# Order of a pair's seven up products: the three that read x itself first, the four that read sums of x behind them

## The edit

The product `S4`, whose x factor is the block (1, 1) of x itself, moves from the sixth place to the third; `S2`, `S1` and `S3` each move back by one. Each product keeps its half bank. `READ_BY` gives for each place which of the previous pair's four combines must be over before the bank is written again. The counts of finished products for which VectorE's first and second combine wait grow from 3 to 4 and from 5 to 6.

```diff
-        PRODUCTS = ((A11, (0, 0), ps_b[:, 0:HT]), (A12, (1, 0), ps_h[:, 0, 0:HT]), (S2, T2, ps_h[:, 0, HT:]),
-                    (S1, T1, ps_h[:, 1, 0:HT]), (S3, T3, ps_h[:, 1, HT:]), (S4, (1, 1), ps_s[:, 0:HT]),
+        PRODUCTS = ((A11, (0, 0), ps_b[:, 0:HT]), (A12, (1, 0), ps_h[:, 0, 0:HT]), (S4, (1, 1), ps_s[:, 0:HT]),
+                    (S2, T2, ps_h[:, 0, HT:]), (S1, T1, ps_h[:, 1, 0:HT]), (S3, T3, ps_h[:, 1, HT:]),
                     (A22, T4, ps_s[:, HT:]))
+        READ_BY = (0, 1, 3, 1, 4, 4, 3)
...
-                        pe.wait_ge(combined, 4 * t - (3 if i < 3 else 0 if i < 5 else 1))
+                        pe.wait_ge(combined, 4 * (t - 1) + READ_BY[i])
...
-                dve.wait_ge(m_done, 7 * t + 3)
+                dve.wait_ge(m_done, 7 * t + 4)
                 wait(dve, relu_done, s - 1)
                 combine(h_sums[:, C11:U2 + 1:U2 - C11], halves(ps_h[:, 0]),
                         h_sums[:, M1:M1 + 1].to_broadcast([P, 2, HT]))
-                dve.wait_ge(m_done, 7 * t + 5)
+                dve.wait_ge(m_done, 7 * t + 6)
                 dve.wait_ge(combined, 4 * t + 1)
                 combine(h_sums[:, U4:U3 + 1], halves(ps_h[:, 1]), h_sums[:, U2:U2 + 1].to_broadcast([P, 2, HT]))
                 dve.wait_ge(m_done, 7 * t + 7)
```

## The computation

```python
def _moe2_ref(x, w_in, w_out):        # x 1536x512, w_in 512x2048, w_out 2048x512
    h = x @ w_in
    r = np.maximum(h, 0.0)
    g = r * r
    return (g @ w_out).astype(np.float32)
```

## The kernel as it stood

| | |
|---|---|
| median of 3 runs | 622.0 us (621.99 to 622.23) |
| profiled execution, its own time | 622.24 us |
| its span in the trace | 620.4 us |
| PE busy | 613.0 us, 99% of the span |
| DVE busy | 424.5 us, 68% |
| ACT busy | 366.6 us, 59% |
| POOL busy | 294.2 us, 47% |
| share of the ending chain | PE 94%, DVE 4%, issue 1%, ACT 1% |

### One profiled run, no edit

The page is one execution under the profiler, slowest core; times in us unless marked ns, Lnnn a source line. Parts: engine busy times, 40 slices in busy tenths (PEclk is TensorE's granted clock), DMA queues, the critical chain, the costliest instruction groups (busy, mean ns, idle before and its releaser), DMA issues.

```text
span 620.4 us, 11673 instructions
## 1 busy us (share of the span) xinstructions
PE 613.0 (99%) x3517; PEld 532.8 (86%) x3517; DVE 424.5 (68%) x938; ACT 366.6 (59%) x674; POOL 294.2 (47%) x227
## 2 busy tenths in 40 slices
PE   9999999999999999999999999999999999999997
PEld 6888888888888888887888898999889898889895
DVE  8768766665786666644765568767876668866664
ACT  5665555554655555555454557756685656866663
POOL 7236555555555555535555535353445253444341
PEclk9999999999999999999999999999999999999999
DMA  7879443222222221002233310000010000100001
GB/s 178 218 228 270 143 143 102 68 68 73 73 74 81 78 68 44 0 35 77 97 102 102 102 35 1 1 0 2 1 69 2 0 1 1 50 21 0 0 0 68
DMA packets 20046, 41.51 MB, mean 67 GB/s; under 512 B 3040, under 2 KB 9312, under 8 KB 20000
## 3 DMA queue, kind: packets, MB, share of 16 engines
q1 hardware_dynamic: 19424, 40.75, 22.1%
q10 hardware_dynamic: 576, 0.20, 0.2%
HBM read 37.80 MB, written 3.15 MB: 66 GB/s over the span
## 4 chain that ended last, share of the span: by engine, by line
PE 94%; DVE 4%; issue 1%; ACT 1%; POOL 0%; DVEq 0%; ACTq 0%; POOLq 0%
PE ps_y L624 14%; PE ps_y L616 13%; PE ps_y L618 13%; PE ps_h L591 7%; PE ps_h L596 7%; PE ps_h L601 7%; PE ps_b L565 4%; PE ps_h L815 4%; PE ps_h L817 4%; PE ps_h L816 4%; PE ps_b L549 3%; PE ps_s L815 2%; PE ps_s L817 2%; PE ps_s L816 2%; PE ps_y L565 1%; PE ps_s L540 1%
## 5 line engine op out<-in xcount | busy, mean ns | idle before, releaser
L616 PE MATMUL ps_y<-g_hi,wout_hi 128*128 128x512 f32 x384 | 151.1, 393 | 0.1
L618 PE MATMUL ps_y<-g_hi,wout_lo 128*128 128x512 f32 x384 | 150.4, 392 | 0.0
L624 PE MATMUL ps_y<-g_lo,wout_hi 128*128 128x512 f32 x384 | 106.6, 399 | 0.9 <-DVE g_lo L1405 0.9
L1398 DVE TENSOR_SCALAR g_hi<-square,gate 128x512 fp32r<-128x512 f32 x48 | 42.8, 893 | 87.0 <-ACT square L972 87.0
L1541 POOL TENSOR_TENSOR k_lo<-qk_raw,qk_hi 128x512 fp32r<-128x512 f32 x31 | 45.8, 1477 | 99.4 <-DVE qk_hi L1097 99.4
L1559 POOL TENSOR_TENSOR wout_lo<-w_raw,wout_hi 128x512 fp32r<-128x512 f32 x48 | 64.5, 1345 | 48.1 <-ACT wout_hi L940 48.1
L616 PEld LDWEIGHTS ps_y<-g_hi,wout_hi 128*128 128x128 f32 x384 | 72.2, 188 | 15.2 <-issue 0.7
L618 PEld LDWEIGHTS ps_y<-g_hi,wout_lo 128*128 128x128 f32 x384 | 72.2, 188 | 14.0
L624 PEld LDWEIGHTS ps_y<-g_lo,wout_hi 128*128 128x128 f32 x384 | 69.7, 188 | 14.3 <-DVE g_lo L1405 1.4
L1553 POOL TENSOR_TENSOR win_parts<-w_raw,win_parts 128x512 fp32r<-128x512 f32 x48 | 65.5, 1364 | 17.4 <-ACT win_parts L854 13.5
L1026 ACT ACTIVATE relu<-h_sums 128x512 f32<-128x512 f32 x48 | 30.4, 633 | 58.1 <-DVE h_sums L1437 55.9
(11 more groups left out here) (184 smaller groups left out, 1465.7 us busy)
## 6 DMA issues: line engine op xcount, KB each, us to landing
w_raw<-w_in SPq DMA_DIRECT2D x32, 512.0 KB, 3.9
qk_raw<-qk_in SPq DMA_DIRECT2D x67, 192.0 KB, 3.3
values<-v_in SPq DMA_DIRECT2D x40, 132.0 KB, 2.1
out<-staged SPq DMA_DIRECT2D x12, 256.0 KB, 2.3
w_raw<-qk_in SPq DMA_DIRECT2D x4, 192.0 KB, 4.8
qk_raw<-qk_in SPq DMA_DIRECT2D x4, 128.0 KB, 3.5
w_raw<-qk_in SPq DMA_DIRECT2D x4, 128.0 KB, 3.0
values<-v_in SPq DMA_DIRECT2D x6, 66.0 KB, 2.8
```

Source lines behind the costliest of these rows:

```text
L616: nc.tensor.matmul(ps_y[:, k, 0:n], wout_hi[:, j % 2, k * P:(k + 1) * P], g, start=bank_read is not None, stop=False)
L618: nc.tensor.matmul(ps_y[:, k, 0:n], wout_lo[:, j % 2, k * P:(k + 1) * P], g, start=False, stop=False)
L624: nc.tensor.matmul(ps_y[:, k, 0:n], wout_hi[:, j % 2, k * P:(k + 1) * P], g_lo[:, j % 2, 0:n], start=False, stop=stop).then_inc(down_done, 1)
L1398: nc.vector.tensor_scalar(g_hi[:, j % 2, 0:size], squares, s_gate, b_gate, ALU.mult, ALU.add).then_inc(g_hi_done, 1)
```

## On the chip

New time over old: 0.9978, so close to no change.

| | before | after |
|---|---|---|
| median | 622.01 us (15 runs, 621.81 to 622.23, but for one of 867.57) | 620.75 us (15 runs, 620.46 to 620.94) |
| ratio after to before | | 0.9978, 95% interval 0.9971 to 0.9985 |
| profiled execution, its own time | 622.24 us | 620.46 us |
| its span in the trace | 620.4 us | 618.7 us |
| TensorE's waits from 300 us on | 1.0 us, two | none |

The kernel became 1.26 us faster, 0.2%. The run of 867.57 us is a slow one and left out of the ratio.

What follows compares the result with a forecast made beforehand. TensorE was taken to bound the kernel where the change acts. Two waits, 1.42 us together, less about 0.1 us of remainder gave a gain of 1.3 us, from 622.0 to 620.7 us, range 620.3 to 621.5 us.

Steps and rivals of the forecast that it cites:

- That TensorE bounds the block and waits only twice: Second block: TensorE bounds it and waits twice, about 0.5 us each by the profile, for the first x sum's low part.
- The price of a wait, read from the starts as 0.71 us: At two round starts: next matmul 0.63 us late, its successor 0.20 us behind instead of 0.12; 0.71 us lost each.
- One product fills 0.71 us, one for one: In each gap at a round start: one product needing no sum, six matmuls at 0.12 us, fills about 0.71 us.
- The chain starts up to 0.1 us later, a remainder of up to 0.05 us stays, slack is about 0.08 us: VectorE's chain to t_lo: starts up to 0.1 us later; up to 0.05 us remains per place; 0.08 us to spare.
- That nobody waits for the later combines in the other periods: Other periods: the lateness falls under the 5 us of down products, so nobody waits.
- The way to the other side: All 24 periods: later second combine delays squares and weights, TensorE waits 0.1 us each; about 623.1 us; slower 0.04.
- The sum: Whole kernel: 1.42 us from two waits less about 0.1 us of remainder, 1.3 us gained, giving 620.7 us.

## Looking back

### Why the prediction was right

The main cause, shown by the runs: TensorE waited at the start of the second and of the third round for the low part of the first sum of x, 0.7 us each time, and the product moved ahead of that sum fills almost exactly this time. In the traces the two first periods went from 11.19 and 11.20 us to 10.52 and 10.50 us, 1.37 us in sum; the median went from 622.01 to 620.75 us. With the new order in the first period of each round alone the kernel took 620.64 us; with it in all the other periods alone, 622.00 us. With the old order throughout, but 504 of the 512 columns left out of the last of four VectorE sums ahead of the wait, it took 621.00 us against 622.14: the wait for that chain is what counts, by whatever means it goes.

- **That TensorE bounds the block and waits only twice** was right for waits of any size. None is listed after the change, and the periods that neither waited nor are the block's first two last 10.42 to 10.48 us before and after.
- **The price of a wait, read from the starts as 0.71 us** and not from the idle time of about 0.5 us, was right. By the idle times the gain would have been 1.0 us; it is 1.26 us in the medians and 1.37 us in the two periods. The profile's idle time runs from a modelled end: these matmuls are listed with 0.28 us each and start every 0.12 us, so the last one's listed end lies 0.16 us past the next one's due start. The weight load behind the wait showed 0.65 us of idle time in the kernel before, nearer the true price (`444.17 0.19 PEld L815 LDWEIGHTS ps_h<-t_hi,wp_hi 128*128 128x128 f32 x1 [0.65 <-issue]`). The Trainium skill, Perfetto Trace Analysis, "Per-instruction lifecycle", in its part on the tensor engine's instructions, says that TensorE's end times are estimated from the instruction's size and an SBUF delay and are "a model, not a measurement"; this trace agrees, with 0.28 us listed against 0.12 us between starts.
- **One product fills 0.71 us, one for one**: right. With one product fewer ahead of the sum each wait grew by 0.7 us and the kernel took 623.49 us against 622.14.
- **The chain starts up to 0.1 us later, a remainder of up to 0.05 us stays, slack is about 0.08 us**: right. The third combine came 0.08 us later against TensorE's products, but `t_lo` only 0.02 us, which leaves about 0.06 us of slack; a step of 0.15 us instead of 0.12 is left, and the first periods are 0.03 to 0.05 us longer than 10.47. With one more VectorE addition of 0.6 us in the chain the kernel took 621.93 us against 622.12 for the kernel before, nearly all of the gain given back.
- **That nobody waits for the later combines in the other periods** missed in one of them. In the block's second period TensorE's down products write PSUM banks that VectorE still reads; VectorE came there 0.07 us later, and the period lasts 10.61 us instead of 10.56. The three traces with the new order in the block's first period all show 10.61 us, the four with the old order there 10.53 to 10.56, whatever the order in the second. The link through these banks is read from the traces and was not tested alone.
- **The way to the other side**, the later second combine delaying squares and weights until TensorE waits in all 24 periods, did not happen: with the new order in 21 of 24 periods alone the time was 622.00 us against 622.14 us before.
- **The sum**, 1.42 us less 0.1 us, 1.3 us, 620.7 us: measured 1.26 us, 620.75 us. By the lengths of the periods the two waits had cost 1.45 us; 0.08 us stay at these places and 0.05 us are lost in the second period, for which the forecast had nothing. That leaves 1.32 us. The 1.78 us between the two profiled executions are no measure of it: 0.42 us of them lie ahead of the second block, where nothing was changed.

### What to carry to other kernels

When an engine that is otherwise always busy waits at the start of a stage for operands still being made, put all work that needs none of them first; what it gains is at most the smaller of the work moved and the wait (here both were 0.71 us). Read the wait from the distance of starts, not from the profile's idle time, where matmuls are pipelined. Then compare the new due time with the end of the chain: here about 0.06 us was left, so one more instruction in that chain takes the gain away. And ask who else waits for what comes later by the new order: at a place where TensorE was already held up by VectorE, 0.07 us of lateness cost 0.05 us.

### What the runs showed of the hardware

- A matmul that had really waited started 0.24 us after the end of the first `t_lo` subtraction, the one it waited for, while in the same chain the steps from VectorE to ScalarE and from ScalarE to VectorE took 0.02 us each; and its successor followed 0.20 us behind it instead of 0.12. Each of these waits thus cost about 0.08 us more than the late start alone: 0.71 us lost with a start 0.63 us late.
- Cutting a 512-column VectorE subtraction in a chain of four to 8 columns made the four take 2.34 us instead of 2.87, so 0.53 us less, although a full one stood for 0.70 us in the chain. In that chain a tiny instruction is not free: about 0.17 us stays.
